# Eleven pairs in place of eight for the third and fourth weight's chunks, and two reorderings at the start

### Which function is being tuned?

```python
out[:, :, sl] = intra + inter                     # attention, blocks of 64 tokens
...
X = np.fft.fft(np.fft.fft(x, axis=1), axis=2)
u = x + np.real(X)
un = (u - mean(u)) / np.sqrt(var(u) + 1e-06)
x = u + np.maximum(un @ w1, 0.0) @ w2
...
xn = (x - mean(x)) / np.sqrt(var(x) + 1e-06) * g_ln
return x + np.maximum(xn @ w3, 0.0) @ w4
```

### What was edited?

For weights 3 and 4, chunk c was split in pair 17+c (up, high part and low part), and the fourth weight's in pair 18+c (high) and 19+c (low). Now two tables name the pairs: eight of the pairs 17 to 27 for the third weight, eight of 19 to 29 for the fourth, with the high part made at the end of the pair before. In pair 24, the first of stage 3, the low part of the third weight's chunk comes after the residual sums. The DMA transposes of stage 3 stand at other places of the loading loop, and two of GpSimd's token sums move ahead of weight sums. In stage 0, `up_lo` comes ahead of `hidden_lo(n, 1)`, and `down_hi(0, i)` moves from the end of pair i-1 to the middle of pair i. Ahead of the pairs, `up_lo(0, 1)` moves from behind the first normalisation to ahead of `combine(0)`, and the first statistics take the tiles in the order 1, 3, 0, 2, the even ones waiting by themselves for GpSimd's rows.

```diff
--- before.py
+++ after.py
@@ -66,6 +66,8 @@
 X_FIRST = {4: (1,), 5: (3,), 6: (5,)}, {5: (1,), 6: (3,), 7: (5,)}
 X_SECOND = {3: (0,), 4: (2,), 5: (4,), 6: (6,)}, {4: (0,), 5: (2,), 6: (4,), 7: (6,)}
 W1_CHUNK = {1: 3, 2: 4, 4: 5, 5: 6, 6: 7}
+W3_CHUNK = dict(zip((17, 18, 20, 21, 23, 24, 26, 27), range(SLOTS)))
+W4_CHUNK = dict(zip((19, 20, 22, 23, 25, 26, 28, 29), range(SLOTS)))
 
 
 def token_rows(b, t):
@@ -391,9 +393,8 @@
                     if c > 2:
                         sp.wait_ge(wl_done[3], c - 2)
                     load_down(sp, 1, c - 1, raw4[(c - 1) % 2], w4_in[(c - 1) % 2])
-                for table in (X_FIRST, X_SECOND):
-                    for k in table[0].get(c, ()):
-                        flip(GROUPS, k)
+                for k in {3: (0,), 4: (1, 2, 3, 4), 5: (5, 6)}.get(c, ()):
+                    flip(GROUPS, k)
             for s in range(GROUPS + 1, STAGES):
                 for n in range(7):
                     flip(s, n)
@@ -886,20 +887,18 @@
                         x_hi(prep, k)
                 if n in W1_CHUNK:
                     up_hi(0, W1_CHUNK[n])
-                if 1 <= n - PAIR * (GROUPS - 1) <= SLOTS:
-                    up_hi(1, n - PAIR * (GROUPS - 1) - 1)
+                if n in W3_CHUNK:
+                    up_hi(1, W3_CHUNK[n])
                 hidden_hi(n, 1)
-                if n == 0:
-                    down_hi(0, 0)
+                if s == 0:
+                    down_hi(0, i)
                 act.wait_ge(p3_done, n + 1)
                 if n > 1:
                     act.wait_ge(hl_done, 2 * (n - 2) + 2)
                 nc.scalar.activation(z[n % 2][:, 0, HT:TOK], a, ACT.Copy, scale=H_SCALE).then_inc(z12_out, 1)
                 hidden_hi(n, 0)
-                if s == 0 and i < SLOTS - 1:
-                    down_hi(0, i + 1)
-                if 2 <= n - PAIR * (GROUPS - 1) < SLOTS + 2:
-                    down_hi(1, n - PAIR * (GROUPS - 1) - 2)
+                if n + 1 in W4_CHUNK:
+                    down_hi(1, W4_CHUNK[n + 1])
 
             for f in range(5):
                 y_columns(f)
@@ -1148,7 +1147,10 @@
 
 
                 step = LN_STEPS * s
-                if tiles[0] == 0:
+                if s == 0:
+                    dve.wait_ge(addB, 2)
+                    dve.wait_ge(fix_done, 1)
+                elif tiles[0] == 0:
                     if s < GROUPS:
                         dve.wait_ge(addA, 2 * s + 2)
                         dve.wait_ge(addB, 2 * s + 2)
@@ -1156,8 +1158,10 @@
                     else:
                         dve.wait_ge(res_done, NT * (s - GROUPS + 1))
                 for t in tiles:
+                    if s == 0 and t == 0:
+                        dve.wait_ge(addA, 2)
                     last = nc.vector.bn_stats(stats[:, t, :], U[:, NT * (s % GROUPS) + t, :])
-                if tiles[-1] < NT - 1:
+                if tiles == (0, 1):
                     return
                 last.then_inc(ln_step, 1)
                 dve.wait_ge(ln_step, step + 1)
@@ -1241,7 +1245,6 @@
                 prep = s + 1 if s + 1 < STAGES else None
                 late = 1 if s == 0 else 0
                 a = chain[n % 2]
-                second_ffn = n - PAIR * (GROUPS - 1)
 
                 if n > 1:
                     dve.wait_ge(hl_done, 2 * (n - 2) + 2)
@@ -1270,12 +1273,12 @@
                     combine(2)
                 if n == 1:
                     fix_row(1)
+                if n in W1_CHUNK:
+                    up_lo(0, W1_CHUNK[n])
                 hidden_lo(n, 1)
                 if s > 0 and i == 0:
                     add_residual(s - 1, 0)
                     add_residual(s - 1, 1)
-                if n in W1_CHUNK:
-                    up_lo(0, W1_CHUNK[n])
                 if prep is not None:
                     if i == late:
                         statistics(prep, (0, 1))
@@ -1290,10 +1293,10 @@
                     down_lo(0, i)
                 if s == 1:
                     largest(2 + i // 4, 2 * i % SLOTS + 1)
-                if 1 <= second_ffn < SLOTS + 1:
-                    up_lo(1, second_ffn - 1)
-                if 3 <= second_ffn < SLOTS + 3:
-                    down_lo(1, second_ffn - 3)
+                if n in W3_CHUNK and i > 0:
+                    up_lo(1, W3_CHUNK[n])
+                if n in W4_CHUNK:
+                    down_lo(1, W4_CHUNK[n])
                 if n == 2 * PAIR:
                     walls(2, 5)
                 hidden_lo(n, 0)
@@ -1302,6 +1305,8 @@
                 if s > 0 and i == 0:
                     add_residual(s - 1, 2)
                     add_residual(s - 1, 3)
+                if n in W3_CHUNK and i == 0:
+                    up_lo(1, W3_CHUNK[n])
                 if prep is not None:
                     if i == late + 2:
                         normalise(prep, (2, 3))
@@ -1331,14 +1336,14 @@
             largest(1, 2)
             largest(1, 3)
             up_lo(0, 0)
+            up_lo(0, 1)
             combine(0)
             fix_row(0)
             combine(1)
-            statistics(0, range(NT))
+            statistics(0, (1, 3, 0, 2))
             row_scale(0)
             normalise(0, range(NT))
             largest_of_all(1)
-            up_lo(0, 1)
             x_sum(0)
             x_sum(1)
             x_lo(0, 0)
@@ -1518,14 +1523,14 @@
                 x_sum(2, k)
             up_sums(1, 0)
             up_sums(1, 1)
-            up_sums(1, 2)
             scale_rows(3)
             x_sum(3, 0)
             x_sum(3, 1)
+            up_sums(1, 2)
+            x_sum(3, 2)
             up_sums(1, 3)
+            x_sum(3, 3)
             up_sums(1, 4)
-            x_sum(3, 2)
-            x_sum(3, 3)
             up_sums(1, 5)
             up_sums(1, 6)
             up_sums(1, 7)
```

### What does the profiler show before the change?

One profiled execution on the slowest core, in us unless ns is written; L12 is line 12 of the kernel. 1 busy time (PEld: TensorE's weight loads), 2 busy tenths in 40 slices (PEclk: granted clock), 3 DMA queues, 4 the chain that ended last, 5 costly groups with the idle time before them and its releaser, 6 DMA issues.

```text
span 600.7 us, 10765 instructions
## 1 busy us (share of the span) xinstructions
PE 584.0 (97%) x4063; PEld 395.6 (66%) x4063; DVE 359.4 (60%) x637; ACT 234.6 (39%) x476; POOL 157.6 (26%) x141
## 2 busy tenths in 40 slices
PE   8999998999999999999989998999999999999997
PEld 4899765776666666666656565666666666666663
DVE  2277859997776776656769677653355543422223
ACT  0232366644564233423546654334223333323231
POOL 0635883244350002004173640240000600000000
PEclk9799999999999999999999999999999999999999
DMA  7999990000032734733216562012100123000001
GB/s 223 375 348 387 388 258 15 1 19 2 1 71 55 208 106 126 166 78 106 70 36 113 141 151 71 1 36 53 36 1 1 29 60 106 36 36 2 0 1 71
DMA packets 78516, 59.87 MB, mean 100 GB/s; under 512 B 39418, under 2 KB 65666, under 8 KB 77060
## 3 DMA queue, kind: packets, MB, share of 16 engines
q1 hardware_dynamic: 76260, 54.49, 31.7%
q10 hardware_dynamic: 1728, 3.15, 1.4%
q0 software_dynamic: 480, 1.57, 1.0%
HBM read 43.73 MB, written 6.30 MB: 83 GB/s over the span
## 4 chain that ended last, share of the span: by engine, by line
PE 77%; DVE 9%; DMA 3%; ACT 3%; issue 3%; POOL 2%; SPq 1%; DVEq 0%; ACTq 0%; POOLq 0%
PE bank L620 34%; PE bank L600 30%; PE bank L452 3%; PE bank L501 3%; PE bank L417 2%; PE bank L447 2%; DMA arena<-w 2%; DVE arena L1226 1%; DVE arena L1084 1%; DMA arena<-attn 1%; PE bank L430 1%; ACT arena L858 1%; DVE arena L1085 1%; DVE arena L1092 1%; PE bank L556 1%
## 5 line engine op out<-in xcount | busy, mean ns | idle before, releaser
L620 PE MATMUL bank<-arena 128*128 128x512 f16 x1152 | 287.4, 379 | 3.9 <-DVE arena L1234 2.3
L600 PE MATMUL bank<-arena 128*128 128x256 f16 x2016 | 259.4, 273 | 3.1 <-issue 1.8
L600 PEld LDWEIGHTS bank<-arena 128*128 128x128 f16 x2016 | 196.2, 98 | 78.2 <-DVE arena L1085 2.1
L620 PEld LDWEIGHTS bank<-arena 128*128 128x128 f16 x1152 | 112.0, 98 | 91.2 <-issue 2.8
L1226 DVE SCALAR_TENSOR_TENSOR arena<-arena 128x512 f16<-128x512 f32 x96 | 72.2, 752 | 72.8 <-ACT arena L858 72.7
L858 ACT ACTIVATE arena<-arena 128x512 f16<-128x512 f32 x96 | 60.4, 629 | 101.0 <-DVE arena L1267 95.6
L1261 DVE SCALAR_TENSOR_TENSOR arena<-bank,arena 128x256 f32<-128x256 f32 x48 | 20.2, 422 | 64.6 <-PE bank L600 64.5
L1445 POOL TENSOR_TENSOR arena<-arena 128x512 f32<-128x512 f32 x12 | 18.6, 1569 | 88.3 <-DVE arena L1190 88.3
L897 ACT ACTIVATE arena<-bank 128x256 f32<-128x256 f32 x48 | 18.3, 381 | 57.3 <-PE bank L600 57.3
L1202 DVE TENSOR_TENSOR arena<-arena 128x512 f16<-128x512 f32 x42 | 33.1, 795 | 10.8 <-ACT arena L842 10.8
L1267 DVE SCALAR_TENSOR_TENSOR arena<-bank,arena 128x256 f32<-128x256 f32 x48 | 20.2, 421 | 27.8 <-PE bank L600 27.8
(11 more groups left out here) (103 smaller groups left out, 521.0 us busy)
## 6 DMA issues: line engine op xcount, KB each, us to landing
arena<-w SPq DMA_DIRECT2D x48, 256.0 KB, 4.7
arena<-w SPq DMA_DIRECT2D x24, 512.0 KB, 4.0
arena<-attn SPq DMA_DIRECT2D x10, 1024.0 KB, 8.2
x_dram<-arena ACTq DMA_DIRECT2D x12, 256.0 KB, 6.2
out<-arena SPq DMA_DIRECT2D x12, 256.0 KB, 2.1
arena<-attn SPq DMA_DIRECT2D x4, 512.0 KB, 4.2
arena<-c SPq DMA_DIRECT2D x1, 1153.5 KB, 11.4
arena<-arena SPq DMA_TRANSPOSE x35, 3.1
```

The costliest lines, as they stand in the source:

```text
L600: last = nc.tensor.matmul(bank_, wst[:, i, wx, w, kt, :], xs[s % 2][:, x, ux, :, kt, :], start=not started and k == 0, stop=k == 5, skip_g ...
L620: last = nc.tensor.matmul(ops[t][:], hT[n % 2][:, half, hx, t * P:(t + 1) * P], wdn[:, i, wx, half * DM:(half + 1) * DM], start=first and ...
```

### How long did it take before?

| quantity | value |
|---|---|
| time, median of 3 | 603.95 us (602.69 to 604.63) |
| profiled execution | 602.97 us, span 600.7 us |
| PE busy | 584.0 us (97%) |
| DVE busy | 359.4 us (60%) |
| ACT busy | 234.6 us (39%) |
| POOL busy | 157.6 us (26%) |
| granted TensorE clock, mean | 0.994 |

### What happened to the run time?

New time over old: 0.9877, so faster.

The changed kernel takes 596.17 us (595.28 to 597.38), the kernel before 603.73 us: a ratio of 0.9877, 95% interval 0.9852 to 0.9901, that is 7.4 us (6.0 to 8.9) faster. The prediction was 597.0 us.

The account below looks back on a forecast made before the run. The prediction took TensorE to bound the pairs, so only its waits could be won: 5.0 + 1.0 + 0.4 + 0.6 = 7.0 us, and 603.95 - 7.0 = 597.0 us, range 594.5 to 601.5.

Parts of the forecast that it names:

- the main term: Pairs 18 to 25, where weights 3 and 4 are split: 6.9 us lost, 5.0 us expected back.
- the late features: Down chunk moved off ScalarE's path to these features: frees most of a 0.6 us wait, 0.4 us expected.
- the start: Ahead of the turning matmuls: statistics of two tiles run before GpSimd's sum ends, 0.6 us expected.
- pairs 20, 23 and 26: Pairs that still hold two chunks under the new tables, given as why not all 6.9 us come back.
- pairs 25 to 29: Way to lose: these pairs, which lost nothing, start to wait for chunks, 1 to 2 us each; 606 us with five.
- pairs that hold everything at once: Rest of the 6.9 us: pairs holding an up chunk, a down chunk, token splits and late weight loads together.
- the residual sums: Pair 24's sums stand behind a weight chunk on VectorE: a TensorE wait of 2.3 us, part of the 6.9 us.
- The term for pairs 4 to 7: Stage 0, 1.6 us lost: low part ahead of the hidden split readies the next pair's weights sooner, 1.0 us expected.

### Why was the prediction right, term by term?

The forecast was 597.0 us (range 594.5 to 601.5), 7.0 us off; measured were 596.17 us and 7.4 us off. The direction, the size and the place of the main term were right. That the total came so close is in part luck: the late features brought over twice their term and the start lost time in place of winning it, and these two misses nearly cancelled; and the stretches at full clock add up to 5.8 us only (3.86 + 0.12 from pair 17 on, 2.16 in stage 0, less 0.32 at the start). Where the other 1.6 us come from is not shown. A part is likely the granted clock, which the prediction did not count: at the old schedule's residual wait it fell in three of four profiles, at a price of 1.9 to 2.3 us, and that wait is gone.

The main cause of the gain is that the split of weights 3 and 4 was spread from eight pairs per weight over eleven. With the tables, the transposes' and sums' order and the residuals' place put into the old kernel by themselves the time was 598.45 us, ratio 0.9916, 5.1 of the 7.4 us (3.7 to 6.3). In the traces pairs 17 to 25 take 88.5 us instead of 94.9. Two places make up 5.0 of these 6.4 us. In pair 19 it is 2.7 us: some 1.9 because ScalarE no longer has a weight chunk between the tokens' split, for which it waits on GpSimd, and the eviction (the copy out of TensorE's bank) that TensorE needs, and 0.85 because GpSimd's sums of one chunk no longer delay VectorE there. In pair 25 it is the residual wait, 2.3 us. The parts of this block were not run apart, except the residuals' place; how much of it the transposes' new places bring is open.

The term for this stretch was 5.0 us net. Measured: 6.4 us won in pairs 17 to 25 and 2.5 us lost in pairs 26 to 28, 3.9 net. The prediction held back 1.9 us for pairs 20, 23 and 26, which still hold two chunks. Those lost nothing (9.07, 9.65 and 9.64 us). It had named pairs 25 to 29 that start to wait as the way to lose, at 1 to 2 us each, and one of them did; that it counted nothing for this in its sum was made up by the doubt in the wrong place. It put the old loss to pairs that hold everything at once. What the traces show is more definite: a weight chunk on VectorE beside GpSimd's scaling takes 4.3 us and not 2.1 and delays the normalised tokens, and ScalarE, which waits for those, has the next weight chunk ahead of the eviction that TensorE needs. The new tables take the up chunk out of pair 19 and put one into pair 27. With the chunk moved from 27 to 28 the kernel took 593.58 us, with the one in 26 moved to 25 instead 594.40 us.

The Trainium skill, SBUF — State Buffer, section Who interferes with whom, says that a VectorE instruction with two SBUF inputs contends with a GpSimd instruction that reads SBUF. The traces agree: the chunk's split reads two operands in SBUF, the scaling reads SBUF, and the chunk's larger half took 2.29 us beside the scaling and about 1.27 without, and the scaling of two tiles 3.65 us beside it and 2.74 without.

The prediction gave 2.3 us of the loss to the residual sums that stood behind a weight chunk. In the old schedule putting them first brought 1.4 us (93.5 and not 94.9 us for pairs 17 to 25) at full clock and 2.7 us (1.3 to 4.2) by device time; in the new one undoing it changed nothing (88.49 us for those pairs, 596.91 us). The residual wait was the last link of late chunks, and the tables with the new order of transposes and sums take it away without the residuals' new place.

The term for pairs 4 to 7, 1.0 us, was right: 1.08. The chain of the old kernel shows the chunk's low part behind two hidden splits that the next pair did not need yet; the down chunk was moved in the same run, so its share is not known. The term for the late features, 0.4 us, was too small: 1.03 us between pairs 0 and 1 (7.40 to 6.37). The wait of 0.6 us that the prediction bounded it by is only what stood directly before one matmul; ScalarE's down chunk of 1.04 to 1.13 us left the path as a whole, and the old kernel's chain had it there twice. The reordering of stage 0 (pairs 0 to 7), put into the old kernel by itself, took 600.39 us, ratio 0.9963.

The term for the start, 0.6 us, failed. The order of the statistics by itself brings the turning those 0.6 us forward (11.9 and not 12.5 us from ScalarE's copy of the first feature sums to the turning). The step that failed is that the weight chunk moved ahead of the first features was put at nothing. The whole new start in the old kernel gave 604.62 us, ratio 1.0023 (1.0000 to 1.0045). From the copy to the turning it took 12.83 us. The early chunk makes GpSimd's sums run beside VectorE's placements, the additions that put the features into the token tiles (1.85 and not 1.31 us), and a small operation (0.52 and not 0.17) and gives back more than the order wins. The profile of the changed kernel reaches pair 0 0.9 us sooner all the same: its sequence transform begins at 64.05 us and the old one's at 66.92, in code that the change does not touch and in which the old one's clock had fallen to 0.50, and 2.0 us of that are lost again, 0.3 by the above and 1.7 by a fall of the granted clock at the turning, which executions with the old start show too.

### What carries over to other kernels?

Spread preparation work so that no period holds the work that waits for another engine and the work behind which an urgent eviction stands; after a spread look for the old wait in the next stage, where the same meeting may have been rebuilt, and move one chunk. Work moved early is free only if nothing it releases on another engine runs beside a critical operation. A wait marked "issue" is to be followed on the engine whose semaphore the matmul needs, to the first long wait there.

### What did the runs show of the hardware?

Operations of VectorE from two SBUF operands took 1.8 to 2.5 times as long beside GpSimd's scaling: 2.29 and not 1.27 us for 128x1024, 1.75 and not 0.69 for 128x512, and GpSimd's own two of 128x512 took 3.65 and not 2.74. A VectorE operation of 128x4 from one operand took 0.52 and not 0.17 us, ending with GpSimd's sum beside it.

The granted clock fell to 0.5, 1.2 GHz, at the turning in some executions and not in others of kernels with the same start, after a wait of 2.1 to 2.9 us, and cost 1.6 to 1.7 us each time; it also stayed full after waits of 2.1, 2.8 and 2.9 us. At the old kernel's residual wait in pair 25 it stayed at 2.4 GHz in one profile (wait 2.3 us, 94.9 us for pairs 17 to 25) and fell in three others of kernels with the same code there (waits 2.6, 2.6 and 3.2 us; 96.8 to 97.2 us), so the removed wait is worth more in some executions than its own 2.3 us.
